# Attention of tiles 2 and 3 moved forward behind the first layer's steps, with k of tiles 1 to 3 transposed by TensorE

**Trace summary.** The page is one execution under the profiler, slowest core; times in us unless marked ns, Lnnn a source line. Parts: engine busy times, 40 slices in busy tenths (PEclk is TensorE's granted clock), DMA queues, the critical chain, the costliest instruction groups (busy, mean ns, idle before and its releaser), DMA issues.

```text
span 487.9 us, 8981 instructions
## 1 busy us (share of the span) xinstructions
PE 468.7 (96%) x3053; PEld 451.2 (92%) x3053; DVE 327.2 (67%) x640; ACT 215.1 (44%) x546; POOL 238.0 (49%) x255
## 2 busy tenths in 40 slices
PE   7998899989999999998999999998999999999996
PEld 5887899979999999998999999998999999988996
DVE  7585984958887554669888564578889532237563
ACT  2352455353645424155745424245655422245652
POOL 6431556726657225335657324245666422235673
PEclk9999999997999999999999999999999999999999
DMA  7867446172444593222454394214443310004563
GB/s 115 176 127 164 132 118 202 40 193 47 116 114 117 107 145 93 68 66 74 110 119 115 102 155 114 68 26 103 120 117 91 96 37 0 1 12 120 135 125 100
DMA packets 83129, 49.82 MB, mean 102 GB/s; under 512 B 43508, under 2 KB 81932, under 8 KB 83084
## 3 DMA queue, kind: packets, MB, share of 16 engines
q1 hardware_dynamic: 82940, 49.08, 42.4%
q10 hardware_dynamic: 144, 0.16, 0.1%
HBM read 47.23 MB, written 2.00 MB: 101 GB/s over the span
## 4 chain that ended last, share of the span: by engine, by line
PE 71%; DVE 14%; issue 6%; POOL 3%; ACT 3%; DMA 2%; SPq 0%; DVEq 0%; ACTq 0%; POOLq 0%
PE bank L1127 36%; PE bank L1140 15%; PE bank L1143 7%; PE bank L1086 4%; DVE u L866 2%; PE bank L1074 2%; DMA shared<-in_moe_w_out 2%; PE bank L1022 2%; DVE xr L820 2%; DVE xn L827 1%; DVE win L836 1%; PE bank L1081 1%; PE bank L1097 1%; POOL w L975 1%; PE bank L1179 1%
## 5 line engine op out<-in xcount | busy, mean ns | idle before, releaser
L983 POOL TENSOR_TENSOR hidT<-hid,hidT 128x384 fp32r<-128x384 f32 x112 | 117.7, 1051 | 196.8 <-ACT hidT L606 196.7
L606 ACT CAST hidT<-hid 128x384 fp32r<-128x384 f32 x112 | 57.4, 513 | 118.7 <-DVE hid L849 77.4
L1127 PE MATMUL bank<-x2T,win 128*128 128x384 f32 x512 | 102.1, 344 | 1.9 <-DVE win L836 1.1
L1127 PEld LDWEIGHTS bank<-x2T,win 128*128 128x128 f32 x512 | 90.0, 193 | 3.4 <-DVE win L836 2.1
L843 DVE SCALAR_TENSOR_TENSOR u<-th,bank 128x384 f32<-128x384 f32 x48 | 26.5, 552 | 75.9 <-ACT th L631 75.9
L1127 PE MATMUL bank<-xT,wg 128*128 128x384 f32 x384 | 75.3, 338 | 2.0 <-DVE u L843 2.0
L1127 PE MATMUL bank<-xT,wv 128*128 128x384 f32 x384 | 75.5, 339 | 0.6 <-DVE hid L849 0.6
L1127 PEld LDWEIGHTS bank<-xT,wg 128*128 128x128 f32 x384 | 65.6, 188 | 3.8 <-DVE u L843 2.3
L1127 PEld LDWEIGHTS bank<-xT,wv 128*128 128x128 f32 x384 | 66.7, 188 | 1.6 <-DVE hid L849 0.9
L1140 PE MATMUL bank<-w,hidT 128*128 128x320 f32 x360 | 63.6, 312 | 1.3 <-POOL w L975 1.2
L975 POOL TENSOR_TENSOR w<-shared,w 128x320 fp32r<-128x320 f32 x60 | 53.3, 888 | 14.2 <-ACT w L625 14.2
(11 more groups left out here) (138 smaller groups left out, 630.0 us busy)
## 6 DMA issues: line engine op xcount, KB each, us to landing
shared<-in_moe_w_out SPq DMA_DIRECT2D x38, 320.0 KB, 5.4
shared<-in_moe_w_in SPq DMA_DIRECT2D x34, 256.0 KB
dx<-m_rows SPq DMA_DIRECT2D x9, 512.0 KB, 4.1
shared<-in_moe_w_in SPq DMA_DIRECT2D x34, 128.0 KB
k_in<-in_k SPq DMA_DIRECT2D x12, 160.0 KB, 4.3
v_in<-in_v SPq DMA_DIRECT2D x12, 160.0 KB, 4.6
o_in<-in_o_gate SPq DMA_DIRECT2D x12, 160.0 KB, 4.4
shared<-in_moe_w_gate SPq DMA_DIRECT2D x6, 256.0 KB
```

Of the source, the lines that this page charges most:

```text
L606: a.copy(hidT[:, i % NH, 0], hid[:, i % 2]).then_inc(s_hid_hi, 1)
L983: gp.tensor_tensor(hidT[:, i % NH, 1], hid[:, i % 2], hidT[:, i % NH, 0].bitcast(F32), ALU.subtract).then_inc(s_hid_lo, 1)
L1127: last = te.matmul(dst, w[:, blk, col:col + P], x[:, part, xb, :], start=(n == 0), stop=(n == len(terms) - 1))
```

**Starting point.**

| | before |
|---|---|
| median of 3 runs | 489.48 us |
| the profiled execution's own time | 489.75 us |
| its span | 487.9 us |
| PE busy | 468.7 us (96%) |
| PEld busy | 451.2 us (92%) |
| DVE busy | 327.2 us (67%) |
| ACT busy | 215.1 us (44%) |
| POOL busy | 238.0 us (49%) |
| DMA packets | 83129, of them 43508 under 512 B |

**Task.**

```python
for t in range(S):                                   # B=2, H=8, S=768, D=40, all float32
    m_new = maximum(f[t] + m, i[t])
    f_stab, i_stab = exp(f[t] + m - m_new), exp(i[t] - m_new); m = m_new
    C = f_stab * C + i_stab * outer(v[t], k[t])
    n = f_stab * n + i_stab * k[t]
    y[t] = sigmoid(o[t]) * (C @ q[t]) / maximum(abs(n @ q[t]), 1)
x  = y as 1536 tokens x 320
xn = x / sqrt(mean(x * x) + 1e-6) * rms_g            # first layer, d_ff = 1536
x  = (silu(xn @ w_gate) * (xn @ w_val)) @ w_out
h  = x @ w_in                                        # second layer, d_ff = 2048
out = (max(h, 0) + alpha * min(h, 0)) @ w_out2
```

**Patch.** The list of steps is now written out by hand: `BEHIND` for tiles 2 and 3 (woven into tiles 1 and 2) and `BEHIND_FIRST` for tile 1 (woven into tile 0). In `BEHIND` the last group's steps `state`, `inter` and `S` move to the end of the first layer, with `S` behind `inter`. k of tiles 1 to 3 is transposed by TensorE from `k_in` into a bank and copied by ScalarE; its VectorE transposes, the tile `kd` and its DMAs go. q stays with VectorE. In tile 0's first layer the late weight pieces are split two layer steps later each; three of them are loaded ahead of tile 1's inputs; the loads of the second layer's first `w_in` blocks no longer wait for the last `w_out` piece. The inputs of tiles 2 and 3 are asked for at the end of the second layer's stream. ScalarE's copies of `xn` for groups 0 and 1 move to the last group's `norm`.

```diff
-    ATT += [("scale", _g - 1)] * (_g > 0) + [("state", _g), ("inter", _g), ("intra", _g)] + [("norm", _g)] * (_g == G - 1)
+    ATT += [("state", _g), ("inter", _g), ("intra", _g)] + [("scale", _g - 1)] * (_g > 0) + [("norm", _g)] * (_g == G - 1)
 ATT += [("scale", G - 1)] + [("xT", g) for g in range(G)]
+OPEN = [a for a in ATT if a[0] not in ("scale", "xT")]
+for _g in range(1, G):
+    OPEN.insert(OPEN.index(("S", _g)) + 1, ("scale", _g - 1))
+OPEN.append(("scale", G - 1))
 MLP = [("gate", 0), ("val", 0)]
...
-MARKS = [(0, 0), (2, 0), (10, 6), (14, 7), (34, 22), (35, 23), (37, 24), (38, 25), (57, 37), (58, 37), (68, 38), (69, 40), (71, 40)]
...
+BEHIND_FIRST = {
+    ("val", 3): "rows0", ("out1", 2): "rows1", ("gate", 4): "rows2", ("out1", 3): "rows3 rows4 rows5",
+    ("val", 5): "gates0", ("gate", 6): "qT0", ("val", 6): "kT0", ("out1", 5): "D00", ("gate", 7): "D10",
+    ("val", 7): "S0", ("out1", 6): "state0", ("gate", 8): "inter0", ("val", 8): "intra0",
+    ("gate", 9): "qT1", ("val", 9): "kT1", ("out1", 8): "norm0", ("val", 10): "D01", ("out1", 9): "D11",
+    ("gate", 11): "S1", ("out1", 10): "state1", ("x2", 0): "inter1", ("x2T", 0): "intra1",
+    ("in", 2): "qT2 kT2", ("out2", 0): "scale0", ("out2", 1): "norm1", ("out2", 2): "D02", ("in", 5): "D12",
+    ("in", 6): "S2", ("in", 7): "state2", ("in", 8): "inter2", ("out2", 6): "intra2", ("out2", 7): "scale1",
+    ("out2", 8): "norm2", ("out2", 9): "scale2", ("out2", 13): "xT0", ("out2", 14): "xT1 xT2"}
+BEHIND = {
+    ("val", 1): "rows0", ("out1", 0): "rows1", ("gate", 2): "rows2", ("val", 2): "rows3", ("out1", 1): "rows4 rows5",
+    ("gate", 4): "gates0", ("gate", 5): "qT0", ("val", 5): "kT0", ("out1", 4): "D00", ("gate", 6): "D10",
+    ("val", 6): "S0", ("out1", 5): "state0", ("gate", 7): "inter0", ("val", 7): "intra0",
+    ("out1", 6): "qT1 kT1", ("gate", 8): "norm0", ("val", 8): "D01", ("out1", 7): "D11",
+    ("gate", 9): "S1", ("val", 9): "state1", ("out1", 8): "inter1", ("gate", 10): "intra1", ("val", 10): "qT2",
+    ("out1", 9): "kT2 scale0", ("gate", 11): "norm1", ("val", 11): "D02 D12",
+    ("out1", 10): "state2", ("x2", 0): "inter2", ("x2T", 0): "S2", ("in", 1): "intra2",
+    ("out2", 1): "scale1", ("out2", 3): "norm2", ("out2", 5): "scale2", ("out2", 13): "xT0", ("out2", 14): "xT1 xT2"}
...
-LATE_BEHIND = [1] + list(range(2, 2 * (len(PIECES) - EARLY) + 1, 2))
...
+LATE_BEHIND = [1] + list(range(4, 2 * (len(PIECES) - EARLY) + 3, 2))
...
             def load_group(t, g):
 
                 n = G * t + g
-                if t < 2:
-                    sp.wait_ge(s_kT_mm, BACK + n - 2)
+                sp.wait_ge(s_kT_mm, BACK + n - 2)
...
                 load_split(qd(n), q, t, g, s_load_qd[n % 2])
-                if n == G:
-                    sp.wait_ge(s_const, N_CONST)
-                else:
-                    sp.wait_ge(s_kT, n)
-                load_split(kd, k, t, g, s_load_kd)
...
             for n in range(2, EARLY):
                 load_piece(n)
             load_rows(1)
+            for n in range(EARLY, EARLY + 3):
+                load_piece(n)
             for g in range(G):
                 load_group(1, g)
             load_qk(1, 0)
...
-            sp.wait_ge(s_w_hi, len(PIECES))
+            sp.wait_ge(s_w_hi, len(PIECES) - 1)
             sp.wait_ge(s_wgv_lo, 2 * NPC)
             sp.wait_ge(s_wv_lo, NPC)
-            sp.wait_ge(s_wo_lo, NPC)
             for p in range(2):
                 load_win(p, p)
+            load_qk(1, 2)
+            sp.wait_ge(s_wo_lo, NPC)
             load_w2(0, 0, 0)
-            load_qk(1, 2)
             spread_m(1, 2)
-            stream(0)
-            store(0)
-            for t in range(1, NT - 1):
-                load_rows(t + 1)
-                for g in range(G):
-                    load_group(t + 1, g)
-                load_qk(t + 1, 0)
+            for t in range(NT - 1):
                 stream(t)
+                if t < NT - 2:
+                    load_rows(t + 2)
+                    load_group(t + 2, 0)
+                    load_qk(t + 2, 0)
                 store(t)
+                if t < NT - 2:
+                    for g in range(1, G):
+                        load_group(t + 2, g)
...
                 elif what == "kT":
-                    if opening(t):
-                        act.wait_ge(s_kT_mm, BACK + n + 1)
-                        act.wait_ge(s_S_mm, BACK + 2 * n)
-                        a.copy(kT[0:KP, :, :], quad(A[2])[0:KP]).then_inc(s_kT, 1)
+                    act.wait_ge(s_kT_mm, BACK + n + 1)
+                    act.wait_ge(s_S_mm, BACK + 2 * n)
+                    a.copy(kT[0:KP, :, :], quad(A[2])[0:KP]).then_inc(s_kT, 1)
                     if g == 0:
...
+                elif what == "norm" and g == G - 1 and not opening(t):
+                    for c in range(G - 1):
+                        act.wait_ge(s_xn, BACK + G * t + c + 1)
+                        a.copy(xn[:, c, DM:DUP], xn[:, c, DM - REM:DM]).then_inc(s_xn_dup, 1)
+                elif what == "scale" and (opening(t) or g == G - 1):
                     act.wait_ge(s_xn, BACK + n + 1)
                     a.copy(xn[:, g, DM:DUP], xn[:, g, DM - REM:DM]).then_inc(s_xn_dup, 1)
...
-                elif what == "kT" and not opening(t):
-                    dve.wait_ge(s_load_kd, 64 * (n - G + 1))
-                    dve.wait_ge(s_S_mm, BACK + 2 * n)
-                    blocks(kT, kd).then_inc(s_kT, 1)
...
+                    dve.wait_ge(s_xn, BACK + n)
...
-                elif what == "qT" and g < G - 1 and not opening(t):
+                elif what == "qT" and not opening(t) and (t > 1 or g < G - 1):
                     drop(n)
-                elif what == "inter" and g == G - 2 and not opening(t):
+                elif what == "inter" and g == G - 2 and t == 1:
                     drop(n + 1)
-                elif what == "kT" and (g < G - 1 or opening(t)):
+                elif what == "kT" and (t != 1 or g < G - 1):
                     weigh(n, g, t)
-                elif what == "intra" and g == G - 2 and not opening(t):
+                elif what == "intra" and g == G - 2 and t == 1:
                     weigh(n + 1, g + 1, t)
...
+            def last_scores_late(t, g):
+
+                return t > 1 and g == G - 1
...
-                elif what in ("qT", "kT") and opening(t):
+                elif what == "kT" or what == "qT" and opening(t):
...
+                        if last_scores_late(t, g):
+                            pe.wait_ge(s_tmp, n + 1)
...
-                    pe.wait_ge(s_pT, BACK + 2 * n + 1)
+                    if last_scores_late(t, g):
+                        pe.wait_ge(s_qT, n + 1)
+                        pe.wait_ge(s_hsum, n)
+                    else:
+                        pe.wait_ge(s_pT, BACK + 2 * n + 1)
...
-                        pe.wait_ge(s_gate_step, gate_steps(t + 1))
+                        pe.wait_ge(s_kT, n + 1)
...
+                        pe.wait_ge(s_pT, BACK + 2 * (G * t + G))
...
```

More of the change, by code:

```diff
@@ L72, with steps, merged @@
 MLP += [("out2", J2 - 2), ("out2", J2 - 1), ("y", 0)]
-MARKS = [(0, 0), (2, 0), (10, 6), (14, 7), (34, 22), (35, 23), (37, 24), (38, 25), (57, 37), (58, 37), (68, 38), (69, 40), (71, 40)]
-def merged():
-    out, k = [], 0
-    for n, item in enumerate(MLP):
-        out.append(("mlp", item))
[L84 to L89, removed]
+def steps(text):
+    return [(word[:-1], int(word[-1])) for word in text.split()]
+BEHIND_FIRST = {
[8 rows of a table added]
+BEHIND = {
[8 rows of a table added]
+def merged(behind):
+    out = []
+    for item in MLP:
+        out.append(("mlp", item))
+        out += [("att", a) for a in steps(behind.get(item, ""))]
+    assert sorted(a for kind, a in out if kind == "att") == sorted(ATT)
     return out
@@ L102 @@
 PIECE_BEHIND = [("inter", 0), ("scale", 0), ("inter", 1), ("scale", 1), ("inter", 2)]
-OPENING = [a for a in ATT if a[0] != "xT"] + [("xT", G - 1)]
+OPENING = OPEN + [("xT", G - 1)]
 for _g in range(G - 1):
@@ L113 @@
 KEEP_GATE = 5
-LATE_BEHIND = [1] + list(range(2, 2 * (len(PIECES) - EARLY) + 1, 2))
-MERGED = merged()
+LATE_BEHIND = [1] + list(range(4, 2 * (len(PIECES) - EARLY) + 3, 2))
+MERGED = merged(BEHIND)
 EPILOGUE = [("mlp", m) for m in MLP]
@@ L122 @@
 FIRST = []
-for _item in MERGED:
+for _item in merged(BEHIND_FIRST):
     FIRST.append(_item)
@@ L168, in program @@
         kT = sb("kT", [P, PAIRS, CH])
-        kd = sb("kd", [P, PAIRS * QW])
         decay_rhs = sb("decay_rhs", [P, H, CH], F32R)
@@ L336, in program @@
         s_load_qd = [sem(f"s_load_qd{p}") for p in range(2)]
-        s_load_kd = sem("s_load_kd")
-        N_CONST, N_CONST_DVE = 19, 6
+        N_CONST, N_CONST_DVE = 18, 6
         def gate_steps(t):
@@ L516, in _ @@
             load_qk(1, 0)
-            for n in range(EARLY, len(PIECES)):
+            for n in range(EARLY + 3, len(PIECES)):
                 load_piece(n)
@@ L593, in att @@
                     last.then_inc(s_dx, 1)
```

(8 more changed lines are left out.)

**After the run.** Slower: a run takes 1.5% more time than it did.

The changed kernel took 497.16 us in the median of 4 runs (495.76 to 500.2); the kernel before took 489.75 us beside it. The ratio is 1.0148, with a 95% interval of 1.0105 to 1.0191: slower by about 7 us. The profiled execution took 497.56 us, with a span of 495.7 us against 487.9.

What follows compares the result with a forecast made beforehand. The prediction took TensorE, busy for 96% of the span, as the bound. Its terms: 489.5 - 4.0 - 1.5 + 4.3 - 3.0 = 485.3 us, with a range of 481.0 to 490.5 us.

Steps and rivals of the forecast that it cites:

- Shorter hold-ups, 1.0 us a tile: Tiles 0 to 2: less VectorE work and third-group steps moved from the second layer's start shorten TensorE's hold-ups, 3.0 us together.
- The clock behind the transposition of x2 in tile 0, 3.3 us: Tile 0, 107.5 to 126 us: clock of 0.82 behind a hold-up by the late w_out2 load costs 3.3 us.
- 4.0 us off at the end of tile 0's first layer: Tile 0: w_in loads issued a piece earlier, so w_out2 should land before it is needed; 4.0 us less.
- 1.5 us off the rest of it: Rest of tile 0's first layer: three weight pieces are loaded earlier; 1.5 us less.
- 36 transposes cost 4.3 us: TensorE: 36 more transposes, 4.8 us at the rate of nine in 1.20 us, or a little less in the stream; 4.3 taken.
- The way to the other side that was named: Tile 0: last w_out piece split later, w_out2 late, hold-up and low clock stay, transposes paid in full; 493.8 us; slower 0.17.

Runs made afterwards that it cites:

- the changed list and all its places mended: Changed kernel with last group's exponentials behind x2T, group 1's norm behind out1 9, tile 1's gates behind out1 4, 20 throwaway matmuls in the opening: 487.02 us, 0.9936.

**Why the prediction was wrong.**

The forecast was 485.3 us, faster; it came out at 497.16 us. The main cause: the new list for tiles 2 and 3 puts the last group's eight exponentials on ScalarE (2.44 us) ahead of its copies of x2, the first layer's output, for which TensorE waits to transpose it. TensorE stood still there for 1.95 us in tile 1 and again in tile 2 (0.85 us each before), and in the profiled execution its clock then fell to half behind the second, which cost another 3.4 us. With these exponentials alone moved behind the transposes the kernel took 1.0003 of the kernel before's time, in place of 1.0138; with the whole list of tiles 2 and 3 put back to the one that tile 1 has, 0.9975.

In the profiled execution the miss of some 12 us has two parts. About 6.8 us are low clock, of which the sum had none left. The other 5 us stand in tiles 1 and 2: each was to take 0.4 us more than before (1.4 for its share of the transposes, less 1.0 for shorter hold-ups), and at full clock they took 2.7 and 3.3 us more.

Point by point:

- Shorter hold-ups, 1.0 us a tile, since VectorE loses its transposes of k and the third group's steps leave the second layer's start, where VectorE is nearly full. This step failed, in its sign: in tile 1 TensorE was idle for 2.8 us in place of 1.5. The second layer did win: it took 48.7 us in place of 53.4, of which some 3.2 us are matmuls that only moved (the second group's `intra`, and the third group's `state` and `inter`), 0.7 us waits that went, and 0.8 us are not traced. But the first layer took 7.4 us more: those 3.2 us, 1.1 us for the transposes of k, 2.0 us more of TensorE waiting for the other engines (2.8 against 0.85), and 1.1 us in which TensorE counts as busy and that are not traced. The forecast asked how full VectorE was in a stretch, and not what each engine has to do just before the one point where all of TensorE's next work depends on it. At the end of a layer there is such a point: nothing of the second layer can start before x2 is copied, transposed and split. ScalarE works its list off in order, so it came to the x2 copies only when the exponentials were done. The Trainium skill says of the engines other than TensorE, on the page "TensorE: Matmul & The Clock Gate" in its table of specifications, that their queues are strictly first in, first out, while TensorE pulls weight loads ahead; the trace agrees, ScalarE ran the exponentials from 225.24 us and the copies from 227.68.
- The clock behind the transposition of x2 in tile 0, 3.3 us, goes. It did: the granted clock there is 1.00 from 107 to 117 us. But the forecast took the low clock for one place that a single late load had spoilt, and put that of every other place at nothing. This step failed too. In these traces the clock can fall behind each hold-up of TensorE near 2 us, and while the change took away the one in tile 0 (2.1 us), it made three more: at the matmuls for the gates of tile 1 (1.99 us) and at the transposition of x2 in tiles 1 and 2. Filling only the last two with matmuls that compute nothing took 4.6 us off the changed kernel (497.25 to 492.61), with the transposition no earlier and the span times granted clock, about the span at full clock, the same (488.4 against 488.6).
- 4.0 us off at the end of tile 0's first layer and 1.5 us off the rest of it. Tile 0 as a whole won 2.6 us, with 2.5 us of low clock in it, behind the opening's last hold-up and at the gates. With the low clock of both kernels taken out it won 1.8 us, as much as the forecast has for tile 0 (0.7 and 1.5 us, less 0.4 for the transposes net of shorter hold-ups). With the old list put back for tiles 2 and 3 and the clock high it won 4.9 us as timed (115.3 against 120.2). So this part held; how far each of its two terms did is open.
- 36 transposes cost 4.3 us. They take 0.36 us a group, 3.2 us in all. Alone, on the kernel before, k by TensorE cost 1.7 us in the median, 1.1 at the same clock. In the changed kernel k back on VectorE took 3.1 us off by the ratios (1.0138 to 1.0074), 0.9 at the same clock; with tile 1's list for all tiles, the gates a layer step later and eight more throwaway matmuls in the opening it was the other way round, and k by TensorE was faster (487.32 us, a ratio of 0.9946, against 489.29 us, 0.9998). So the transposes cost less than the sum had for them, and they are not what it missed.
- The way to the other side that was named, a late w_out2 and transposes paid in full, 493.8 us, was not the one that came. The range ended at 490.5 us because no new hold-up was priced.

Not settled: how much of the gain in tile 0 is the earlier w_in loads and how much the other order of tile 1's attention; the two were not run apart.

**What to carry to other kernels.**

Before steps are moved within the lists of engines that work in order, find the points where the busiest engine has nothing else to do (the end of a layer, a transposition that all depends on), and read for every other engine what now stands ahead of its part there; its busy share doesn't tell. If a hold-up of the matmul engine of about 2 us can't be avoided, look at the granted clock behind it over several executions, and try matmuls that compute nothing in the gap. Compare versions at the same granted clock (span times clock) as well as by the median, or one fall of the clock hides a gain of the same size; take the mean of several executions of each, since single ones of a kernel differ by a few us in that product too.

**What the hardware showed that was not expected.**

The same hold-up may be followed by a full clock or by half of it. In one execution of the changed kernel the transposition of x2 waited 1.95 us in tile 1 and 1.96 us in tile 2, with the same instructions around both, and the granted clock behind the first was 1.00 (230 to 232 us), behind the second 0.58, 0.50, 0.50 and 0.72 (343 to 351 us). Ten executions of the kernel took 492.6 to 500.2 us with clocks of 0.977 to 0.996. The page "TensorE: Matmul & The Clock Gate" of the Trainium skill, in its section "What's actually happening", says that the monitor behind the gate runs freely and does not reset when a kernel starts. The trace agrees so far as equal hold-ups fared differently; what decided between them no run here shows.

The kernel before has two such places, the last transposes of the opening (a wait of 2.0 us) and the transposition of x2 in tile 0 (2.1 us). With both filled with matmuls that compute nothing its clock was 0.994 to 1.0 in place of 0.986 to 0.997, and it took 488.07 us in place of 489.88. Without them its executions took 487.33 to 493.86 us; the five with a granted clock of 0.999 to 1.0 took 487.3 to 488.2 us. So of the 489.5 us that were measured first, some 2 us were clock. The version with the changed list and all its places mended gained 0.6% (487.02 us), and that is the clock that no longer falls, not less work: at full clock the two are equal (484.8 and 484.7 us).
